# Attention in 64-wide array tiles for the state and the inter product, ordered two units deep

## The chip, the cores and the metric

The kernel runs on one core of a Trainium2 chip. The metric is the time of one execution on the device in microseconds; the median of three runs stands for a kernel. The profile and the trace are of one further execution, taken by the hardware profiler. TensorE (PE in the rows; PEld is its weight load) does the matmuls, VectorE is DVE, ScalarE is ACT, GpSimd is POOL, and SyncE is SP, which issues most DMAs.

## What is computed

Three stages follow each other: a decayed linear attention, a dense two-layer network with a squared ReLU, and a network of eight experts with one expert per token. The change is in the first. Cut to what matters (`block` splits the sequence; the result does not depend on its length, and the kernel uses 128 where the reference uses 64):

```
q, k, v: (2 batches, 8 heads, 768, 64);  lam: one decay per head, about 0.97 to 0.99
for each block b of the sequence:
    intra = (qb @ kb^T * Dmask) @ vb            # Dmask[i, j] = lam ** (i - j) for i >= j, else 0
    inter = (qb * lam ** (i + 1)) @ kv_state
    out[b] = intra + inter
    kv_state = lam ** block * kv_state + (kb * lam ** (block - 1 - i))^T @ vb
x = out as (1536 tokens, 512);  x = (relu(x @ w_in) ** 2) @ w_out;  then the experts
```

## The kernel before, in words

There are 12 units n = 0 to 11: six blocks of 128 tokens for each of two batches, the batches alternating. A unit holds all eight heads, as four pairs g of two heads r; a pair fills 128 partitions with 2 x 64 head dimensions. Every engine has its own program, and semaphores alone tie them together. The order is written out by hand; nothing is planned by a scheduler.

What PE does for a unit, in float32 (`T`, `qk` and so on are short names of this text):
- T: `unit_T` transposes q into bank 0 and k into bank 1, four 128x128 transposes each.
- qk: `unit_qk` makes the scores, eight matmuls on 64 array rows and 128 columns. Head r = 0 uses the upper rows and writes bank 2, head r = 1 the lower rows and bank 3.
- inter: four matmuls on the full array, one for each pair, of the state `kv` against the decayed queries `qdecT`, into bank 4. `kv` is 128x128 for each pair, and only its two diagonal 64x64 blocks are ever filled; the rest is zero.
- av: eight matmuls on 128 rows and 64 columns, v against the masked scores `sc`, added to bank 4; head r takes array columns and partitions 64r to 64r + 63.
- state: four matmuls on the full array, decayed k against v, into bank 5, 128x128 for each pair, of which DVE takes the two diagonal blocks.

The order on PE is T(n+1), inter(n), av(n), state(n), qk(n+1). ACT copies k (`kT`) and the high part of the result (`x` part 0, rounded to float32r). DVE copies q (`qT`), makes `qdecT`, makes the low part of `x`, adds the new state to the decayed old one in two instructions of 64 partitions, and masks the scores in two instructions (`mask_part`). POOL makes `kdec` and `kvdec` for each unit. q, k and v arrive by three DMAs of 256 KB per unit into four slots; SP issues the loads for a slot when the state product of its last unit is done (`state_mm`). The decay mask `dmask` is made by a DMA round trip through DRAM at the start.

After unit 10, PE runs the first up-projection of the dense network, `up(0, 0)`, ahead of av(11). The dense network then keeps PE busy: tile kt of `w_in` and `w_out` arrives in `raw_in` and `raw_out`, ACT and DVE split it into two float32r parts (`split_in`, `split_out`), and PE takes 12 matmuls up and 12 down for each kt.

Of the kernel before, what the change touches and what calls it, by code (L numbers as in the profile page):

```python
# [25 lines left out]
def build(nc, q, k, v, lam, w_in, w_out, w_gate, w_ogate, w1, w2, out):  # L26
# [34 lines left out]
    with ExitStack() as ctx:  # L61
# [61 lines left out]
        qdecT = take("qdecT", [P, 2, PAIRS, C])  # L123
# [3 lines left out]
        kvdec = take("kvdec", [P, B, PAIRS, P])  # L127
# [81 lines left out]
        bank = [ctx.enter_context(nc.psum_tensor(f"bank{i}", [P, 512], F32)) for i in range(8)]  # L209
# [40 lines left out]
        def diag(t, r):  # L250
            return t[r * D:(r + 1) * D, :, r * D:(r + 1) * D]
# [4 lines left out]
        def _(sp):  # L256
            def load(i, sl, a):
                u, b = sl // B, sl % B
# [4 lines left out]
            def load_unit(i, sl):  # L263
                for a in range(3):
                    load(i, sl, a)

            sp.dma_start(lam_sb[:, :], lam.rearrange("(o h) -> o h", o=1).broadcast_to([P, H])).then_inc(lam_in, 16)
            load(0, 0, 0)
            load(0, 0, 1)
            load(0, 0, 2)  # L270
# [3 lines left out]
            load(0, 1, 0)  # L274
            load(0, 1, 1)
# [4 lines left out]
            load(0, 1, 2)  # L280
            load_unit(0, 2)
            load_unit(0, 3)
            sp.dma_start(wg[:, :, 0:E], w_gate.rearrange("(j p) e -> p j e", p=P),
                         allow_slow_non_contiguous=True).then_inc(wg_in, 16)
            sp.dma_start(wg[:, :, E:2 * E], w_ogate.rearrange("(j p) e -> p j e", p=P),
                         allow_slow_non_contiguous=True).then_inc(wg_in, 16)
# [3 lines left out]
            with sp.Fori(1, NC // U) as i:  # L290
                for sl in range(U * B):

                    sp.wait_ge(state_mm, U * B * (i - 1) + sl + 1)
                    load_unit(i, sl)

            def load_in(kt):
                if kt >= 2:
                    sp.wait_ge(wlo_in, kt - 1)
                sp.dma_start(raw_in[:, kt % 2, :, :], w_in.rearrange("(j p) f -> p j f", p=P)[:, :, kt * P:(kt + 1) * P]
                             ).then_inc(raw_in_in[kt % 2], 16)  # L300
# [6 lines left out]
            load_in(0)  # L307
            load_in(1)
            for kt in range(KT):
                load_out(kt)  # L310
                if kt + 2 < KT:
                    load_in(kt + 2)
# [46 lines left out]
        def _(pool):  # L359
# [42 lines left out]
            def decay(i, first, last):  # L402
                for sl in range(U * B):
                    if last and sl >= B:
                        continue
                    n = U * B * i + sl
                    b = sl % B
                    pool.wait_ge(k_in[sl], 16 * (i + 1))
                    if not (first and sl < B):
                        pool.wait_ge(state_mm, n - 1)  # L410
                    else:
                        pool.wait_ge(mask_in, 16 * (P // SK))
                        pool.wait_ge(tables_ok, 1)
                    nc.gpsimd.tensor_tensor(kdec[:, b, :, :], qkv[:, sl, 1, :].rearrange("p (h d) -> p h d", h=H),
                                            dmask[:, :, C - 1].unsqueeze(2).broadcast_to([P, H, D]),
                                            ALU.mult).then_inc(kdec_ok, 1)
                    if not (first and sl < B):
                        pool.wait_ge(kv_ok, n - 1)
                    nc.gpsimd.tensor_tensor(kvdec[:, b, :, :], kv[:, b, :, :],
                                            lpow_c[:, :].unsqueeze(2).broadcast_to([P, PAIRS, P]),  # L420
                                            ALU.mult).then_inc(kvdec_ok, 1)

            pool.wait_ge(kv_zero, 1)
            decay(0, True, False)
            with pool.Fori(1, NC // U - 1) as i:
                decay(i, False, False)
            decay(NC // U - 1, False, True)


# [43 lines left out]
        def _(act):  # L473
            def before_last():

                split_in(0)
                split_in(1)
                act.wait_ge(wg_in, 32)
                nc.scalar.copy(wg_parts[:, :, 0, :], wg[:, :, :]).then_inc(wghi_ok, 1)

            def attend(i, first, last):
                for sl in range(U * B):
                    n = U * B * i + sl
                    b = sl % B
                    if last and sl == U * B - 1:
                        before_last()
                    if not (last and sl == U * B - 1):

                        act.wait_ge(k_tr, n + 2)
                        if not (first and sl == 0):  # L490
                            act.wait_ge(qk_ok, n)
                        nc.scalar.copy(kT[:, 1 - b], heads(1)).then_inc(kT_ok, 1)  # L492
                    act.wait_ge(av_ok, n + 1)
                    nc.scalar.copy(x[:, i, 0, :, sl * P:(sl + 1) * P], heads(4)).then_inc(xhi_ok, 1)

            act.wait_ge(k_tr, 1)
            nc.scalar.copy(kT[:, 0], heads(1)).then_inc(kT_ok, 1)
            attend(0, True, False)
            with act.Fori(1, NC // U - 1) as i:
                attend(i, False, False)  # L500

            def split_in(kt):
                act.wait_ge(raw_in_in[kt % 2], 16 * (kt // 2 + 1))
                nc.scalar.copy(win[:, kt, 0, :, :], raw_in[:, kt % 2, :, :]).then_inc(whi_in, 1)
# [32 lines left out]
            def mlp(blk, first, last):  # L537
                for kt in range(KT):
# [14 lines left out]
                    if first:  # L553
                        split_out(kt)
                    elif kt in (2, 4, 6, 8):
# [14 lines left out]
            attend(NC // U - 1, False, True)  # L570
# [81 lines left out]
        def _(dve):  # L652
# [34 lines left out]
            def q_part(n, b, free):  # L687

                dve.wait_ge(q_tr, n + 1)
                if free:  # L690
                    dve.wait_ge(qk_ok, n - 1)
                nc.vector.tensor_copy(qT[:, b], heads(0)).then_inc(qT_ok, 1)
                if free:
                    dve.wait_ge(inter_ok, n - 1)
                nc.vector.tensor_tensor(qdecT[:, b], heads(0), qpow[:, :, :], ALU.mult).then_inc(qdec_ok, 1)

            def mask_part(n, b, free):
                dve.wait_ge(qk_ok, n + 1)
                if free:
                    dve.wait_ge(av_ok, n - 1)  # L700
                for r in range(2):
                    last = nc.vector.tensor_tensor(sc[:, b, r], heads(2 + r),  # L702
# [4 lines left out]
            def before_last():  # L707
                split_in(1)
                dve.wait_ge(wghi_ok, 1)
                nc.vector.tensor_tensor(wg_parts[:, :, 1, :], wg[:, :, :], wg_parts[:, :, 0, :].bitcast(F32),  # L710
                                        ALU.subtract).then_inc(wglo_ok, 1)

            def attend(i, first, last):
                for sl in range(U * B):
                    n = U * B * i + sl
                    b = sl % B
                    end = last and sl == U * B - 1
                    if end:
                        before_last()
                    if not end:  # L720
                        q_part(n + 1, 1 - b, not (first and sl == 0))
                    dve.wait_ge(xhi_ok, n + 1)
                    nc.vector.tensor_tensor(x[:, i, 1, :, sl * P:(sl + 1) * P], heads(4),
                                            x[:, i, 0, :, sl * P:(sl + 1) * P].bitcast(F32),
                                            ALU.subtract).then_inc(xlo_ok, 1)
                    if not (last and sl >= B):
                        dve.wait_ge(state_mm, n + 1)
                        dve.wait_ge(kvdec_ok, n + 1)
                        dve.wait_ge(inter_ok, n + 1)
                        for r in range(2):  # L730
                            ins = nc.vector.tensor_tensor(diag(kv[:, b], r), diag(heads(5), r),
                                                          diag(kvdec[:, b], r), ALU.add)
                        ins.then_inc(kv_ok, 1)
                    if last and sl == U * B - 2:
                        split_in(0)
                    if not end:
                        mask_part(n + 1, 1 - b, not (first and sl == 0))
# [5 lines left out]
            with dve.Fori(1, NC // U - 1) as i:  # L743
                attend(i, False, False)
# [535 lines left out]
```

## Time and profile before

| | |
|---|---|
| median of three runs | 573.14 us (572.42 to 575.93) |
| the profiled execution, its own time | 571.83 us |
| its span in the trace | 570.1 us |
| attention, up to the start of up(0, 1) | 74.84 us of the span |
| PE busy in the span | 548.1 us (96%) |

The span leaves 1.7 us around it to the execution's own time. Only the first 75 us of the span are attention; the rest is the two networks. In the rows an engine's name stands before the line of the kernel; "x16" counts instructions. A float32 matmul shows as two records, so eight matmuls show as x16. Of a merged row in the timeline the first figure is the start and the second the length until the end of its last instruction.

### The profile page before, as it was taken

The numbers are of one execution on the slowest core, as the hardware profiler recorded it, in microseconds if no ns is written. First come the engines' busy times: TensorE is split into PE (matmuls) and PEld (weight loads), VectorE is DVE, ScalarE is ACT, GpSimd is POOL, SyncE is SP. The second block draws the span as 40 slices with busy tenths as digits, with TensorE's granted clock in tenths as the row PEclk, the third lists the DMA queues.
The fourth block names the chain that finished last, engine by engine and source line by source line (L and its number), as shares of the span: only waits on it lengthen the run. The fifth ranks groups of instructions, "written<-read, shape, count | busy, mean of one in ns | idle before, by whom it ended". The sixth has DMA issues, their size and how long they took to land.

```text
span 570.1 us, 9273 instructions
## 1 busy us (share of the span) xinstructions
PE 548.1 (96%) x2971; PEld 454.2 (80%) x2972; DVE 265.6 (47%) x417; ACT 220.7 (39%) x346; POOL 62.0 (11%) x76
## 2 busy tenths in 40 slices
PE   7899999999999999999999995899999999999994
PEld 6789888888888887888887884788888888888883
DVE  4787764444333222224453348528144537871110
ACT  1222253443332222224343336237255748862221
POOL 2544000000000000000000000311112111221100
PEclk9999999999999999999999997899999999999999
DMA  8987343333020000042212217717338466931000
GB/s 163 203 179 148 90 131 110 78 108 93 18 75 1 0 1 1 1 149 108 74 37 79 104 41 292 238 41 248 111 93 287 156 230 224 331 118 37 25 18 2
DMA packets 68240, 63.34 MB, mean 111 GB/s; under 512 B 41231, under 2 KB 50447, under 8 KB 68178
## 3 DMA queue, kind: packets, MB, share of 16 engines
q1 hardware_dynamic: 65570, 55.36, 32.9%
q0 software_dynamic: 2640, 7.61, 4.0%
q8 instruction: 15, 0.25, 0.2%
q14 instruction: 15, 0.12, 0.1%
HBM read 56.40 MB, written 7.60 MB: 112 GB/s over the span
## 4 chain that ended last, share of the span: by engine, by line
PE 92%; DVE 3%; DMA 2%; issue 1%; ACT 1%; SPq 0%; POOL 0%; DVEq 0%; ACTq 0%; POOLq 0%
PE bank L1020 23%; PE bank L1099 23%; PE bank L1238 16%; PE bank L1225 15%; PE bank L983 6%; PE bank L1055 2%; PE bank L1005 2%; PE bank L1064 2%; PE bank L1044 2%; PE bank L1109 1%; DMA dmask<-decay_rows 1%; DMA lam_sb<-in_lam 1%; DMA decay_rows<-zrow 0%; DVE wexp L777 0%; DVE zrow L673 0%
## 5 line engine op out<-in xcount | busy, mean ns | idle before, releaser
L1020 PE MATMUL bank<-x,win 128*128 (+1 forms) x576 | 139.1, 392 | 0.0
L1099 PE MATMUL bank<-wout,hsplit 128*128 128x512 f32 x576 | 137.4, 389 | 0.0
L1099 PEld LDWEIGHTS bank<-wout,hsplit 128*128 128x128 f32 x576 | 108.1, 188 | 22.5
L1020 PEld LDWEIGHTS bank<-x,win 128*128 128x128 f32 x576 | 107.2, 188 | 22.5 <-issue 0.2
L1238 PE MATMUL bank<-wexp,h2T 128*128 x384 | 96.0, 399 | 0.0
L1225 PE MATMUL bank<-wexp,xsT 128*128 x384 | 94.2, 394 | 0.8 <-DVE xsT L942 0.8
L1225 PEld LDWEIGHTS bank<-wexp,xsT 128*128 128x128 f32 x384 | 70.8, 188 | 15.0 <-issue 1.0
L1238 PEld LDWEIGHTS bank<-wexp,h2T 128*128 128x128 f32 x384 | 70.1, 188 | 13.3
L792 DVE TENSOR_TENSOR hsplit<-sq_h,hsplit 128x512 fp32r<-128x512 f32 x48 | 33.2, 693 | 82.3 <-ACT hsplit L552 82.1
L942 DVE TENSOR_TENSOR h2T<-bank,h2T 128x512 fp32r<-128x512 f32 x32 | 22.1, 692 | 96.9 <-ACT h2T L626 73.6
L552 ACT CAST hsplit<-sq_h 128x512 fp32r<-128x512 f32 x48 | 29.8, 621 | 87.8 <-PE bank L1099 84.0
L787 DVE TENSOR_TENSOR sq_h<-bank,relu_h 128x512 f32<-128x512 f32 x48 | 33.2, 691 | 63.0 <-ACT relu_h L543 63.0
L937 DVE TENSOR_TENSOR wexp<-raw_e,wexp 128x1024 f32 x48 | 56.4, 1221 | 10.2 <-ACT wexp L535 9.8
L543 ACT ACTIVATE relu_h<-bank 128x512 f32<-128x512 f32 x48 | 28.7, 598 | 72.7 <-PE bank L1020 72.7
L431 POOL DMA_INDIRECT xs<-x_rows,slot_tok x17 | 19.3, 1133 | 304.7 <-DVE slot_tok L911 299.9
L535 ACT CAST wexp<-raw_e 128x1024 f32 x48 | 48.4, 1049 | 8.8 <-issue 8.7
L454 POOL DMA_INDIRECT out<-y,slot_tok x16 | 18.1, 1130 | 166.3 <-ACT y L645 166.3
L645 ACT ACTIVATE y<-bank,slot_scale 128x512 f32<-128x512 f32 x16 | 11.0, 689 | 41.7 <-PE bank L1238 41.7
L983 PEld LDWEIGHTS bank<-ident,h 128*128 128x128 f32 x128 | 15.6, 140 | 5.8 <-ACT h L622 2.2
L983 PE MATMUL bank<-ident,h 128*128 128x128 f32 x128 | 19.5, 274 | 0.1
L702 DVE TENSOR_TENSOR sc<-bank,dmask 128x512 f32<-128x512 f32 x24 | 15.5, 686 | 6.9 <-DMA dmask<-decay_rows 5.9
L492 ACT COPY kT<-bank 128x512 f32<-128x512 f32 x11 | 6.4, 586 | 31.3 <-PE bank L983 31.3
(149 smaller groups left out, 439.5 us busy)
## 6 DMA issues: line engine op xcount, KB each, us to landing
raw_e<-in_moe_w SPq DMA_DIRECT2D x64, 512.0 KB, 4.9
raw_in<-in_moe_w_in SPq DMA_DIRECT2D x16, 256.0 KB, 3.2
raw_out<-in_moe_w_out SPq DMA_DIRECT2D x16, 256.0 KB, 2.8
qkv<-in_q SPq DMA_DIRECT2D x12, 256.0 KB, 3.5
qkv<-in_k SPq DMA_DIRECT2D x12, 256.0 KB, 4.4
qkv<-in_v SPq DMA_DIRECT2D x12, 256.0 KB, 4.5
x_rows<-y_sb SPq DMA_DIRECT2D x12, 256.0 KB, 2.2
dmask<-decay_rows SPq DMA_DIRECT2D x4, 128.0 KB, 3.4
```

Of the source, the lines that this page charges most:

```text
L535: nc.scalar.copy(wexp[:, bass.ds(e % 2, 1), i, 0, :], raw_e[:, i:i + 1, :]).then_inc(ehi, 1)
L543: nc.scalar.activation(relu_h[:, :], bank[kt % 2][:, :], ACT.Relu).then_inc(relu_ok, 1)
L552: nc.scalar.copy(hsplit[:, kt % 2, 0, :], sq_h[:, :]).then_inc(hhi_ok, 1)
L787: nc.vector.tensor_tensor(sq_h[:, :], bank[kt % 2][:, :], relu_h[:, :], ALU.mult).then_inc(sq_ok, 1)
L792: nc.vector.tensor_tensor(hsplit[:, kt % 2, 1, :], sq_h[:, :], hsplit[:, kt % 2, 0, :].bitcast(F32), ALU.subtract).then_inc(hlo_ok, 1)
L937: nc.vector.tensor_tensor(buf[:, :, 1, :], raw_e[:, i:i + 1, :], buf[:, :, 0, :].bitcast(F32), ALU.subtract).then_inc(elo, 1)
L942: nc.vector.tensor_tensor(dst, src, hi.bitcast(F32), ALU.subtract).then_inc(done, 1)
L983: last = nc.tensor.transpose(bank[bk][:, g * P:(g + 1) * P], src[:, g * P:(g + 1) * P], ident[:, :])
L1020: last = nc.tensor.matmul(bank[kt % 2][:, :], win[:, kt, a, j, :], x[:, blk, c, j, :], start=(j == 0 and (a, c) == THREE[0]), stop=(j == J ...
L1099: last = nc.tensor.matmul(bank[4 + r][:, :], hsplit[:, kt % 2, a, r * P:(r + 1) * P], wout[:, kt, c, :], start=(kt == 0 and (a, c) == THRE ...
L1225: ins = nc.tensor.matmul(bank[1 + half][:, :], xsT[:, a, j, :], wts[:, :, j, c, lo:lo + HALF].rearrange("p o f -> p (o f)"), start=(j == 0 ...
L1238: ins = nc.tensor.matmul(bank[5][:, :], h2T[:, a, kt, :], wts[:, :, J + kt // 2, c, lo:lo + DM].rearrange("p o f -> p (o f)"), start=(kt = ...
```

## The change

- The state is kept as 64x64 blocks: `kv` and `kvdec` are half as wide. inter becomes eight matmuls on 64x64 tiles, two array rows halves r by two column halves c. Two banks (4 and 5) take the rows halves, and the partitions the column halves, so the head order of `x` changes: row c*64+d of tile j is head 4c + j, and `w_in` is loaded in that order by two DMAs of 128 KB in place of one.
- state becomes eight matmuls on 128 rows and 64 columns with 64 moving columns, into bank 6; DVE adds it to the old state in one instruction of 128 partitions.
- av stays eight matmuls on 128x64, over banks 4 and 5; qk stays.
- The order on PE is T(n+2), qk(n+1), inter(n), state(n), av(n). The decayed queries have four buffers, not two. Three batches of DVE and ACT work are reordered alike. The copy of q goes from DVE to ACT.
- SP loads q and k of a unit when the transposes and `kdec` of the slot's last unit are done, and v one unit later, when its state and av are done. The first v is issued behind the decay mask, and the third unit's q and k behind it.
- The gate weights `wg` are loaded at kt = 2 of the first block and split at its kt = 14, no longer at the end of attention.
- The loops over units are written out in full.

Layout and SP:

```diff
-        kv = take("kv", [P, B, PAIRS, P])
+        kv = take("kv", [P, B, PAIRS, D])
...
+        def mixed():
+            return banks[:, 4:6, 0:2 * C].rearrange("p k (m c) -> p m k c", m=2)
...
+            def load_qk(n):
+                if n >= U * B:
+                    sp.wait_ge(q_tr, n - U * B + 1)
+                    sp.wait_ge(k_tr, n - U * B + 1)
+                    sp.wait_ge(kdec_ok, n - U * B + 1)
+                load(n, 0)
+                load(n, 1)
+
+            def load_v(n):
+                if n >= U * B:
+                    sp.wait_ge(state_mm, n - U * B + 1)
+                    sp.wait_ge(av_ok, n - U * B + 1)
+                load(n, 2)
...
+            load_qk(0)
             sp.wait_ge(zrow_ok, 1)
...
+            load_qk(1)
             sp.wait_ge(skew_out, 16)
...
                 sp.dma_start(dmask[g * SK:(g + 1) * SK, :, :], skewed).then_inc(mask_in, 16)
...
+            load_v(0)
+            load_qk(2)
+            load_v(1)
...
+            for n in range(3, NU):
+                load_qk(n)
+                load_v(n - 1)
+                if n == NU - 1:
+                    load_in(0)
+            load_v(NU - 1)
             load_in(1)
             for kt in range(KT):
+                if kt == 2:
+                    sp.dma_start(wg[:, :, 0:E], w_gate.rearrange("(j p) e -> p j e", p=P),
...
+                for c in range(2):
+                    rows = w_in.rearrange("(c j d) f -> c d j f", c=2, d=D)[c, :, :, kt * P:(kt + 1) * P]
+                    sp.dma_start(raw_in[c * D:(c + 1) * D, kt % 2, :, :], rows).then_inc(raw_in_in[kt % 2], 16)
```

ACT (`x_hi` waits for av; `q_back` and `k_back` copy q and k):

```diff
+            for n in range(NU):
+                if n >= 1:
+                    x_hi(n - 1)
+                if n + 2 < NU:
+                    q_back(n + 2)
+                    k_back(n + 2)
+                else:
+                    split_in(n + 2 - NU)
```

DVE (`x_lo` waits for `x_hi`, `q_decay` for `q_back`, `mask_part` for qk):

```diff
+            def state_back(n):
+                b = n % B
+                dve.wait_ge(state_mm, n + 1)
+                dve.wait_ge(kvdec_ok, n + 1)
+                dve.wait_ge(inter_ok, n + 1)
+                nc.vector.tensor_tensor(kv[:, b, :, :], bank[6][:, 0:PAIRS * D].rearrange("p (g d) -> p g d", g=PAIRS),
+                                        kvdec[:, b, :, :], ALU.add).then_inc(kv_ok, 1)
...
+            for n in range(NU):
+                if n >= 1:
+                    x_lo(n - 1)
+                if n + 2 < NU:
+                    q_decay(n + 2)
+                if n + 1 < NU:
+                    mask_part(n + 1)
+                if n < NU - B:
+                    state_back(n)
+                else:
+                    split_in(n + 2 - NU)
```

PE:

```diff
+            def unit_inter(n):
+                pe.wait_ge(qdec_ok, n + 1)
+                if n >= B:
+                    pe.wait_ge(kv_ok, n - B + 1)
+                if n:
+                    pe.wait_ge(xlo_ok, n)
+                for m in range(2):
+                    for r in range(2):
+                        rows = slice(r * D, (r + 1) * D)
+                        for c in range(2):
+                            g = 2 * c + m
+                            last = nc.tensor.matmul(banks[c * D:(c + 1) * D, 4 + r, m * C:(m + 1) * C], kv[rows, n % B, g, :],
+                                                    qdecT[rows, n % (U * B), g, :],
+                                                    start=(m == 0), stop=False, skip_group_check=True)
+                last.then_inc(inter_ok, 1)
+
+            def unit_state(n):
...
+                for g in range(PAIRS):
+                    for r in range(2):
+                        h = 2 * g + r
+                        last = nc.tensor.matmul(banks[r * D:(r + 1) * D, 6, g * D:(g + 1) * D], kdec[:, b, h, :],
+                                                qkv[:, sl, 2, h * D:(h + 1) * D], start=True, stop=True)
...
+            unit_T(0)
+            unit_T(1)
+            unit_qk(0)
+            for n in range(NU):
+                if n + 2 < NU:
+                    unit_T(n + 2)
+                if n + 1 < NU:
+                    unit_qk(n + 1)
+                else:
+                    up(0, 0, True)
+                unit_inter(n)
+                if n < NU - B:
+                    unit_state(n)
+                unit_av(n)
```

## Rows read from the trace of the kernel before

**Rows 1.** The page's first part: busy time of each engine, share, instructions.

```profile
PE 548.1 (96%) x2971; PEld 454.2 (80%) x2972; DVE 265.6 (47%) x417; ACT 220.7 (39%) x346; POOL 62.0 (11%) x76
```

**Rows 2.** The chain that ended last, by engine, as shares of the span.

```profile
PE 92%; DVE 3%; DMA 2%; issue 1%; ACT 1%; SPq 0%; POOL 0%; DVEq 0%; ACTq 0%; POOLq 0%
```

**Rows 3.** Windows: attention's steady part, busy time and instructions by engine, clock, DMA.

```profile
core 0: us, PE busy (x) PEld busy (x) DVE busy (x) ACT busy (x) POOL busy (x), PEclk, DMA share, GB/s
20.00:68.00 48.00, 48.00 (x527) 43.08 (x527) 37.25 (x67) 11.13 (x19) 15.48 (x16) 1.00 0.75 158
```

**Rows 4.** Timeline of PE over one unit: start, length, group.

```profile
24.53 1.09 PE L983 MATMUL bank<-ident,qkv 128*128 128x128 f32 x8
25.46 1.06 PE L1044 MATMUL bank<-qdecT,kv 128*128 128x128 f32 x8
26.45 1.09 PE L1055 MATMUL bank<-sc,qkv 128*64 128x128 f32 x16
27.47 1.16 PE L1064 MATMUL bank<-qkv,kdec 128*128 128x128 f32 x8
28.56 1.16 PE L1005 MATMUL bank<-qT,kT 64*128 64x128 f32 x16
29.65 0.55 PE L983 MATMUL bank<-ident,qkv 128*128 128x128 f32 x3
```

**Rows 5.** The end of a qk phase, cut by two windows: what is left.

```profile
24.10 0.50 PE L1005 MATMUL bank<-qT,kT 64*128 64x128 f32 x6
24.32 0.28 PE L1005 MATMUL bank<-qT,kT 64*128 64x128 f32 x2
```

**Rows 6.** Groups by line and form, 20 to 68 us: count, busy us, mean ns.

```profile
L731 DVE TENSOR_TENSOR kv<-bank,kvdec 64x256 f32<-64x256 f32 x18 | 7.5, 417 | 0.1
L692 DVE COPY qT<-bank 128x512 f32<-128x512 f32 x10 | 6.8, 681 | 0.0
L723 DVE TENSOR_TENSOR x<-bank,x 128x512 fp32r<-128x512 f32 x9 | 6.2, 692 | 9.7 <-ACT x L494 9.7
L492 ACT COPY kT<-bank 128x512 f32<-128x512 f32 x10 | 5.9, 586 | 26.1 <-PE bank L983 26.1
```

**Rows 7.** Timeline of the start: what waited for which transfer, and PE's phases.

```profile
12.84 1.86 PE L1044 MATMUL bank<-qdecT,kv 128*128 128x128 f32 x8
14.77 1.29 DVE L702 TENSOR_TENSOR sc<-bank,dmask 128x512 f32<-128x512 f32 x2 [5.86 <-DMA dmask<-decay_rows]
16.20 1.09 PE L1055 MATMUL bank<-sc,qkv 128*64 128x128 f32 x16 [1.50 <-DVE sc L702]
18.32 1.16 PE L1005 MATMUL bank<-qT,kT 64*128 64x128 f32 x16
```

**Rows 8.** Windows: the start's saturated DMA, and the fall and rise of the clock.

```profile
14.50:18.40 3.90, 2.40 (x28) 1.94 (x26) 2.93 (x5) 0.59 (x1) 3.42 (x4) 1.00 1.33 216
346.00:349.00 3.00, 1.08 (x9) 0.68 (x8) 1.63 (x7) 1.67 (x4) 0.00 (x0) 1.00 0.80 263
355.00:359.30 4.30, 4.30 (x62) 4.11 (x60) 3.63 (x20) 2.05 (x3) 2.40 (x3) 0.51 0.19 56
```

**Rows 9.** Timeline of PE from the last units into the dense network.

```profile
70.00 1.13 PE L1044 MATMUL bank<-qdecT,kv 128*128 128x128 f32 x8 [0.41 <-DVE x L723]
70.89 2.99 PE L1020 MATMUL bank<-x,win 128*128 128x512 f32 x12
73.81 1.09 PE L1055 MATMUL bank<-sc,qkv 128*64 128x128 f32 x16
74.84 5.76 PE L1020 MATMUL bank<-x,win 128*128 128x512 f32 x24
```

**Rows 10.** SP's own waits.

```profile
SPq L305 <- DVE wout L755: 61.9, 14, 6.2
```

**Rows 11.** Timeline of PE at small matmuls, 36 of 20 columns, and what follows.

```profile
357.00 1.13 PE L1200 MATMUL bank<-scale_in,in_slot 128*128 128x20 bf16 x36
357.98 1.52 PE L1074 MATMUL bank<-ident 128*128 128x128 f32 x6
```

More of the change, by code:

```diff
@@ L207, in build @@
         split_i = new("split_i", [1, LOOPT + 1], I32)
-        bank = [ctx.enter_context(nc.psum_tensor(f"bank{i}", [P, 512], F32)) for i in range(8)]
+        banks = ctx.enter_context(nc.psum_tensor("banks", [P, 8, 512], F32))
+        bank = [banks[:, i, :] for i in range(8)]
         def heads(b):
@@ L400, in _ @@
                            allow_small_or_imprecise_dtypes=True).then_inc(consts_ok, 1)
[L402 to L421, printed above, removed]
@@ L423, in _ @@
             pool.wait_ge(kv_zero, 1)
[L424 to L427, printed above, removed]
+            for n in range(NU - B):
+                decay(n)
             def gather(t):
@@ L473, in _, with q_back, k_back, x_hi @@
         def _(act):
[L474 to L500, printed above, removed]
+            def q_back(n):
+                act.wait_ge(q_tr, n + 1)
+                if n >= 2:
+                    act.wait_ge(qk_ok, n - 1)
+                nc.scalar.copy(qT[:, n % 2], heads(0)).then_inc(qT_ok, 1)
+            def k_back(n):
+                act.wait_ge(k_tr, n + 1)
+                if n >= 2:
+                    act.wait_ge(qk_ok, n - 1)
+                nc.scalar.copy(kT[:, n % 2], heads(1)).then_inc(kT_ok, 1)
+            def x_hi(n):
+                act.wait_ge(av_ok, n + 1)
+                nc.scalar.copy(x_unit(n, 0), mixed()).then_inc(xhi_ok, 1)
             def split_in(kt):
-                act.wait_ge(raw_in_in[kt % 2], 16 * (kt // 2 + 1))
+                act.wait_ge(raw_in_in[kt % 2], 32 * (kt // 2 + 1))
                 nc.scalar.copy(win[:, kt, 0, :, :], raw_in[:, kt % 2, :, :]).then_inc(whi_in, 1)
@@ L568, in mlp @@
                     nc.scalar.copy(y_sb[:, r, :], bank[4 + r][:, :]).then_inc(y_act, 1)
-            attend(NC // U - 1, False, True)
+            for n in range(2):
+                q_back(n)
+                k_back(n)
+            for n in range(NU):
[6 more added lines that the diff above has]
+                    split_in(n + 2 - NU)
+            x_hi(NU - 1)
             act.wait_ge(init_out, 16)
@@ L685, in _, with q_decay, mask_part @@
             dve.wait_ge(tables_ok, 1)
[L687 to L697, printed above, removed]
+            def q_decay(n):
+                dve.wait_ge(qT_ok, n + 1)
+                if n >= U * B:
+                    dve.wait_ge(inter_ok, n - U * B + 1)
+                nc.vector.tensor_tensor(qdecT[:, n % (U * B)], heads(0), qpow[:, :, :], ALU.mult).then_inc(qdec_ok, 1)
+            def mask_part(n):
                 dve.wait_ge(qk_ok, n + 1)
-                if free:
+                if n >= 2:
                     dve.wait_ge(av_ok, n - 1)
                 for r in range(2):
-                    last = nc.vector.tensor_tensor(sc[:, b, r], heads(2 + r),
+                    last = nc.vector.tensor_tensor(sc[:, n % 2, r], heads(2 + r),
                                                    dmask[:, :, :].rearrange("p (g r) c -> p r g c", r=2)[:, r],
@@ L705, in mask_part @@
                 last.then_inc(masked, 1)
[L707 to L737, printed above, removed]
@@ L739, in _, with x_lo @@
-            q_part(0, 0, False)
-            dve.wait_ge(mask_in, 16 * (P // SK))
-            mask_part(0, 0, False)
-            attend(0, True, False)
-            with dve.Fori(1, NC // U - 1) as i:
-                attend(i, False, False)
+            def x_lo(n):
+                dve.wait_ge(xhi_ok, n + 1)
+                nc.vector.tensor_tensor(x_unit(n, 1), mixed(), x_unit(n, 0).bitcast(F32), ALU.subtract).then_inc(xlo_ok, 1)
+            def state_back(n):
[5 more added lines that the diff above has]
+                                        kvdec[:, b, :, :], ALU.add).then_inc(kv_ok, 1)
@@ L808, in mlp @@
                     nc.vector.tensor_copy(y_sb[:, r, :], bank[4 + r][:, :]).then_inc(y_dve, 1)
-            attend(NC // U - 1, False, True)
+            for n in range(2):
+                q_decay(n)
+            dve.wait_ge(mask_in, 16 * (P // SK))
+            mask_part(0)
+            for n in range(NU):
[9 more added lines that the diff above has]
+                    split_in(n + 2 - NU)
+            x_lo(NU - 1)
             mlp(0, True, False)
@@ L1004, in unit_qk @@
                         rows = slice(r * D, (r + 1) * D)
-                        last = nc.tensor.matmul(bank[2 + r][:, g * C:(g + 1) * C], kT[rows, b, g, :], qT[rows, b, g, :],
-                                                start=True, stop=True)
+                        last = nc.tensor.matmul(banks[:, 2 + r, g * C:(g + 1) * C], kT[rows, n % 2, g, :],
+                                                qT[rows, n % 2, g, :], start=True, stop=True)
                 last.then_inc(qk_ok, 1)
+            def unit_inter(n):
+                pe.wait_ge(qdec_ok, n + 1)
+                if n >= B:
+                    pe.wait_ge(kv_ok, n - B + 1)
+                if n:
+                    pe.wait_ge(xlo_ok, n)
[8 more added lines that the diff above has]
+                last.then_inc(inter_ok, 1)
@@ new lines, in unit_av @@
+            def unit_av(n):
+                sl = n % (U * B)
+                pe.wait_ge(v_in[sl], 16 * (n // (U * B) + 1))
+                pe.wait_ge(masked, n + 1)
+                for j in range(J):
+                    for c in range(2):
+                        h = J * c + j
+                        last = nc.tensor.matmul(banks[c * D:(c + 1) * D, 4 + j % 2, j // 2 * C:(j // 2 + 1) * C],
+                                                qkv[:, sl, 2, h * D:(h + 1) * D], sc[:, n % 2, h % 2, h // 2, :],
+                                                start=False, stop=(j >= J - 2), skip_group_check=True)
+                last.then_inc(av_ok, 1)
```

134 lines of the change are left out of this document (48 added, 86 removed).

## The prediction

> **What bounds the kernel now.** I read the page first: PE is busy for 96% of the span, no other engine for half of it [rows 1], and the chain of work that ended last lies on PE for 92% [rows 2]. A busy PE need not be a full one, so I went on to the stage that the change touches. In the windows of 20 to 68 us PE is busy for all 48.00 us at the full granted clock, DVE for 37.25, POOL for 15.48, ACT for 11.13, and the DMA engines are at 0.75 [rows 3]. The timeline shows one unit: T, inter, av, state, qk, and the next T 5.12 us after the first (24.53 to 29.65), phase touching phase [rows 4]. So attention costs what PE's instructions cost, and from 70.89 us on the dense network does too [rows 9]. A microsecond off PE's phases is a microsecond off the time, as long as nothing else comes late.
>
> **How PE's phases are priced.** From start to next start they are T 0.93, inter 0.99, av 1.02, state 1.09, qk 1.09 us [rows 4]. av and qk have sixteen records on half the array, inter and state eight on all of it, for nearly the same time: two half tiles run side by side. The step is in the cut windows: four records of qk, two side by side at a time, take 24.32 - 24.10 = 0.22 us, so 0.11 for a step [rows 5]. Every phase has eight steps, 0.88 us. The rest is 0.05, 0.11, 0.14, 0.21 and 0.21, together 0.72. It is smallest where the next phase keeps the tile shape (T to inter), so I read it as the cost of the four changes of shape, about 0.18 each.
>
> **The change, part by part.** *inter*, from eight steps to four: sixteen records on quarter tiles, if four run side by side as two do now. No row shows quarters; the nearest is the halves. Best, 4 x 0.11 = 0.44 less in each of 12 units; worst, only two side by side, nothing, or at qk's 68 ns a record some 0.1 more than now. I take four: rows and columns are each split now, in qk and in av, and each split works.
> *state*, from eight full steps to eight half-wide ones: sixteen records side by side in pairs, with 64 columns to load and 64 to stream where av has 64 and 128. If columns set the step it is 0.055, 0.44 less in each of 10 units; if the step has a floor, 0.11 and nothing. Small matmuls at the full clock are not shown, but 36 of 20 columns start within 357.98 - 357.00 = 0.98 us, 0.027 apart, with the clock near its lower level [rows 11, 8]. A pair would need 0.054. I take 0.44.
> *Shape changes*: T to qk to inter to state, none from state to av, one back to T. Four as now, no cost.
> Saved on PE: 12 x 0.44 + 10 x 0.44 = 9.7 us; the unit falls from 5.12 to 4.24.
>
> *The other engines* must keep to 4.24. DVE now spends 37.25 / 48 x 5.12 = 3.97 per unit [rows 3]; it loses the copy of q, 0.68, and one of two state instructions, 0.42 [rows 6]: 2.87. ACT has 1.19 and gains about 0.59 (as its copy of k): 1.78. POOL has 8 units in 15.48 us, 1.94 each, and loses a quarter. All have room. The new order adds waits at the heads of queues. ACT starts with `x_hi(n-1)`, which waits for av(n-1); behind it are the copies of q and k. DVE starts with `x_lo(n-1)`, which waits for ACT; behind it are `q_decay(n+2)` and `mask_part(n+1)`. That chain is 0.59 + 0.69 and some 0.15 of hand-over [rows 6], 1.43 us from the end of av(n-1); PE does T and qk, 2.0 us, before inter(n) needs it. Cost nothing; where T is missing, in units 10 and 11, only qk or up covers it, and there I count a loss of 0.7 for the last masks, `x_lo` and `split_in(0)`, against 0.41 now [rows 9]: +0.3.
>
> *Loads.* 786 KB per unit in 4.24 us is 185 GB/s; in the saturated start the queue moved 216 [rows 8], so 3.64 us per unit: enough. SP's `load_v(n-1)` waits for av, and `load_qk(n+1)` is queued behind it; both still run some two units ahead of need. `w_in` in two halves and the moved `wg` loads are issued where SP waits 61.9 us in 14 waits for the split of `w_out` [rows 10]; their splits fall into ACT's and DVE's idle time in the dense network. Without that cover it would be a DMA issue each, well below a microsecond in all. Nothing.
>
> *The start pays.* Unit 0 no longer finishes first: T(2) stands at the head of PE's queue, and with it qk(1), inter(0), state(0), av(0). Its q and k are behind v(0), behind the mask. The mask has landed at 14.77 [rows 7]; three loads of 262 KB at 216 GB/s, 1.21 us each, put k of unit 2 at 18.4, and half a T phase later, at 18.95, qk(1) starts. Before, it started at 18.32 with inter(0), av(0) and state(0) done and T(2) not [rows 7]. From there to up(0, 1) at 74.84 [rows 9] the old kernel takes 56.52 us. The new one has that, plus 0.99 + 1.02 + 1.09 - 0.93 = 2.17, less 9.7, plus 0.3: 49.3. 18.95 + 49.3 = 68.25, so up(0, 1) comes 74.84 - 68.25 = 6.6 us earlier, and with a dense PE behind it so does the end.
>
> *The clock.* The eight records of inter(0) at 12.84 took 1.86 us [rows 7], later 1.06 [rows 4]: the start runs at the lower of the two levels, and PE came up to the higher one, 2.4 GHz, before av(0) at 16.20 although it then idled for 1.5 us [rows 7]. In the new order PE has only half of T(2) between about 14.6 and 18.4. The stretch 346 to 349, where PE was busy 1.08 of 3.00 us, is followed by the lower level, and PE was still there for 4.30 us of dense work at 0.51 [rows 8]. If the same happens here, dense work at half speed for that long gives 4.30 / 2 = 2.15 us back. Bounds: 0, and about twice that if the rise comes a stretch later. I take 2.15.
>
> **The sum.** Against the profiled execution: 571.83 - 6.6 + 2.15 = 567.4 us. That execution is 1.3 us under the median of 573.14 and within its runs (572.42 to 575.93). I add nothing for this: the scatter of the start's clock may be what sets the old runs apart, and the new kernel has been charged in full for it.
>
> **Rivals.** *Only pairs.* Quarter tiles run two at a time. For: no row shows four, and all that the trace shows is pairs. Against: both splits work by themselves. inter saves nothing: 567.4 + 5.3 = 572.7 us.
> *state keeps its step*, since loading its weights or a fixed cost sets it. For: av loads equally many columns in 0.11. Against: the small matmuls. 567.4 + 4.4 = 571.8 us.
> *A floor for each record*, the rival on the slower side. Its place is PE's issue: av's sixteen records take 1.02 us, 64 ns each, qk's 68 [rows 4], and if that is a floor on matmuls, neither new phase gets under 1.02. Nothing is saved, the start's 3.1 us (2.17, 0.3 and the 0.63 of the later qk(1)) and the clock's 2.15 are paid: 571.83 + 5.3 = 577.1 us. It decides from the point where the two phases together save less than 5.3 of the 9.7 us, 0.48 of 0.88 per unit. Against: records 0.027 apart [rows 11]. The Trainium skill, "TensorE: Matmul & The Clock Gate", section "Wait — 56ns, not 53.3ns?", names such a bound, about 62 ns of sequencer time per matmul when hardware decoding is off; by it the time would be this rival's. The rows just named speak against its being in force here.
> *A long fall of the clock*: twice the price, 569.6 us.
>
> **How the numbers follow.** Forecast 0.60, only pairs 0.12, state keeps its step 0.11, a floor for each record 0.10, a long fall 0.07. The forecast's own range is 565.2 (no fall of the clock) to 570. The whole range must reach the two rivals near 572 and some of their scatter, but not the floor: 565 to 573.5. One per cent, 5.7 us, is about what a measurement of this kernel can tell from no change; the forecast lies at that edge, 567.4. Half of it counts as faster by over 1%, and a little for a start cheaper than I made it: 0.38. Slower by over 1%, over 578.9, needs the floor and a late clock: 0.06. Within 1%: 0.56.
>
> **What would show it.** Right: in the timeline of a middle unit inter's sixteen records at about 0.6 us from start to next start, state's at 0.55 to 0.65, the unit at 4.24, PE without idle time; at the start PE idle until about 18.4 with k of unit 2 as the releaser, and the phases after it at double length for some microseconds; up(0, 1) near 70 us. Wrong: inter or state at 1.0 us or more; idle time on PE released by DVE's `x_lo` or mask or by a load in the middle units; a start that runs at the full clock (then 565.2); a late `w_in` tile in the first block.

## The result and the profile after

The changed kernel takes 566.32 us in the median of four runs (566.18 to 567.01), the kernel before 572.78 us in the median of four (571.59 to 575.93): 6.5 us less. The ratio, which is not taken from the two medians, is 0.9875, with a 95% interval of 0.9847 to 0.9903. The profiled execution took 566.23 us, with a span of 564.5 us, 5.6 us under that of before in both. I had forecast 567.4 us.

On the page PE is as busy as it was [rows 1], with fewer microseconds, and the chain of waits still lies on it [rows 2]; in its list by line a load of k is new, with 1%:

```profile
PE 539.8 (96%) x3147; PEld 443.9 (79%) x3148; DVE 254.2 (45%) x395; ACT 226.4 (40%) x358; POOL 56.9 (10%) x76
PE 90%; DVE 3%; DMA 2%; issue 1%; ACT 1%; ACTq 1%; SPq 0%; POOL 0%; DVEq 0%; POOLq 0%
```

The windows (busy time by engine, granted clock, DMA share, GB/s) answer to [rows 3]; the first five are the start, the last the steady part:

```profile
5.00:10.00 5.00, 1.28 (x8) 0.84 (x8) 2.95 (x8) 1.17 (x2) 0.00 (x0) 0.79 0.61 129
10.00:14.50 4.50, 3.40 (x19) 2.67 (x21) 0.69 (x1) 1.17 (x2) 0.00 (x0) 0.50 1.15 219
14.50:18.00 3.50, 2.11 (x13) 1.41 (x12) 1.29 (x2) 0.21 (x1) 3.21 (x4) 0.50 1.33 220
18.00:22.00 4.00, 4.00 (x42) 3.27 (x44) 1.67 (x3) 0.96 (x2) 0.00 (x0) 0.55 1.33 217
22.00:26.00 4.00, 4.00 (x72) 3.38 (x69) 2.50 (x5) 1.65 (x3) 1.63 (x2) 1.00 1.33 223
25.00:60.00 35.00, 35.00 (x614) 29.66 (x612) 24.57 (x43) 13.27 (x25) 11.40 (x14) 1.00 0.89 191
```

From 25 to 60 us PE is busy for all 35.00 us, so the new waits at the heads of DVE's and ACT's queues never reach it. From 10 to 22 us the clock is at its lower level for the most part.

The timeline of PE, one whole unit and the start of the next (start, length, group), answers to [rows 4]:

```profile
23.30 1.09 PE L980 MATMUL banks<-ident,qkv 128*128 128x128 f32 x8
24.32 1.16 PE L1003 MATMUL banks<-qT,kT 64*128 64x128 f32 x16
25.41 0.67 PE L1018 MATMUL banks<-qdecT,kv 64*64 64x128 f32 x16
26.01 0.69 PE L1032 MATMUL banks<-qkv,kdec 128*64 128x64 f32 x16
26.52 1.04 PE L1043 MATMUL banks<-sc,qkv 128*64 128x128 f32 x16
27.50 1.09 PE L980 MATMUL banks<-ident,qkv 128*128 128x128 f32 x8
```

T takes 1.02 from start to next start, qk 1.09, inter 0.60, state 0.51, av 0.98: a unit of 4.20 us where it was 5.12. The same phases cut by narrow windows, as in [rows 5], give the step:

```profile
25.68 0.40 PE L1018 MATMUL banks<-qdecT,kv 64*64 64x128 f32 x8
25.79 0.29 PE L1018 MATMUL banks<-qdecT,kv 64*64 64x128 f32 x4
...
26.29 0.40 PE L1032 MATMUL banks<-qkv,kdec 128*64 128x64 f32 x8
26.41 0.29 PE L1032 MATMUL banks<-qkv,kdec 128*64 128x64 f32 x4
```

Four records of inter go in 0.11 us, four quarter tiles side by side. Four of state go in 0.12, two pairs: 0.06 for a pair, where a pair of qk takes 0.11 [rows 5].

The start (timeline of PE) answers to [rows 7], the end of attention to [rows 9]:

```profile
13.26 2.08 PE L1003 MATMUL banks<-qT,kT 64*128 64x128 f32 x16
16.64 2.33 PE L980 MATMUL banks<-ident,qkv 128*128 128x128 f32 x8 [1.29 <-DMA qkv<-in_q]
18.90 2.08 PE L1003 MATMUL banks<-qT,kT 64*128 64x128 f32 x16
20.91 0.97 PE L1018 MATMUL banks<-qdecT,kv 64*64 64x128 f32 x16
21.81 0.69 PE L1032 MATMUL banks<-qkv,kdec 128*64 128x64 f32 x16
22.32 1.05 PE L1043 MATMUL banks<-sc,qkv 128*64 128x128 f32 x16
...
62.71 0.67 PE L1018 MATMUL banks<-qdecT,kv 64*64 64x128 f32 x16 [0.41 <-DVE x L714]
64.41 3.02 PE L1059 MATMUL banks<-x,win 128*128 128x512 f32 x12
68.98 5.74 PE L1059 MATMUL banks<-x,win 128*128 128x512 f32 x24
```

PE waits for q of unit 2 until 16.64 (its weight load then for k, until 17.85), T(2) and qk(1) run at about double length, and unit 0 is done at 23.30. up(0, 1) starts at 68.98, 5.86 us earlier than before; the span is 5.6 us shorter, so nearly all of the gain that is there at the end of attention arrives.

### The profile page after: what moved, and what is told of

The parts are those of the page before. It is cut to its first block, busy times and chain, and to the rows that moved or that the text cites. A ratio compares the mean times of both kernels' runs of the same rounds, so it can differ in the third digit from the quotient of the medians.

```text
span 564.5 us, 9599 instructions
## 1 busy us (share of the span) xinstructions
PE 539.8 (96%) x3147; PEld 443.9 (79%) x3148; DVE 254.2 (45%) x395; ACT 226.4 (40%) x358; POOL 56.9 (10%) x76
## 4 chain that ended last, share of the span: by engine, by line
PE 90%; DVE 3%; DMA 2%; issue 1%; ACT 1%; ACTq 1%; SPq 0%; POOL 0%; DVEq 0%; POOLq 0%
PE banks L1059 23%; PE banks L1098 23%; PE banks L1237 16%; PE banks L1224 14%; PE banks L980 6%; PE banks L1003 2%; PE banks L1043 2%; PE banks L1018 1%; PE banks L1032 1%; DMA qkv<-in_k 1%; PE banks L1108 1%; DMA lam_sb<-in_lam 1%; DMA decay_rows<-zrow 0%; DVE wexp L755 0%; DVE zrow L682 0%
## 5 line engine op out<-in xcount | busy, mean ns | idle before, releaser
L1059 PE MATMUL banks<-x,win 128*128 (+1 forms) x576 | 139.1, 392 | 0.0
L1098 PE MATMUL banks<-wout,hsplit 128*128 128x512 f32 x576 | 137.4, 389 | 0.0
L1098 PEld LDWEIGHTS banks<-wout,hsplit 128*128 128x128 f32 x576 | 108.1, 188 | 22.5
L1059 PEld LDWEIGHTS banks<-x,win 128*128 128x128 f32 x576 | 107.2, 188 | 22.7 <-DVE win L727 0.3
L1237 PE MATMUL banks<-wexp,h2T 128*128 x384 | 96.0, 399 | 0.0
L1224 PE MATMUL banks<-wexp,xsT 128*128 x384 | 94.2, 394 | 0.6 <-DVE xsT L939 0.6
L1224 PEld LDWEIGHTS banks<-wexp,xsT 128*128 128x128 f32 x384 | 70.8, 188 | 14.7 <-issue 0.7
L1237 PEld LDWEIGHTS banks<-wexp,h2T 128*128 128x128 f32 x384 | 70.0, 188 | 13.5 <-issue 0.2
L765 DVE TENSOR_TENSOR sq_h<-banks,relu_h 128x512 f32<-128x512 f32 x48 | 33.2, 691 | 62.6 <-ACT relu_h L538 62.6
L934 DVE TENSOR_TENSOR wexp<-raw_e,wexp 128x1024 f32 x48 | 56.4, 1221 | 11.0 <-ACT wexp L530 10.8
L538 ACT ACTIVATE relu_h<-banks 128x512 f32<-128x512 f32 x48 | 28.7, 598 | 72.4 <-PE banks L1059 72.4
```

Source lines behind the costliest of these rows:

```text
L538: nc.scalar.activation(relu_h[:, :], bank[kt % 2][:, :], ACT.Relu).then_inc(relu_ok, 1)
L765: nc.vector.tensor_tensor(sq_h[:, :], bank[kt % 2][:, :], relu_h[:, :], ALU.mult).then_inc(sq_ok, 1)
L934: nc.vector.tensor_tensor(buf[:, :, 1, :], raw_e[:, i:i + 1, :], buf[:, :, 0, :].bitcast(F32), ALU.subtract).then_inc(elo, 1)
L1059: last = nc.tensor.matmul(bank[kt % 2][:, :], win[:, kt, a, j, :], x[:, blk, c, j, :], start=(j == 0 and (a, c) == THREE[0]), stop=(j == J ...
L1098: last = nc.tensor.matmul(bank[4 + r][:, :], hsplit[:, kt % 2, a, r * P:(r + 1) * P], wout[:, kt, c, :], start=(kt == 0 and (a, c) == THRE ...
L1224: ins = nc.tensor.matmul(bank[1 + half][:, :], xsT[:, a, j, :], wts[:, :, j, c, lo:lo + HALF].rearrange("p o f -> p (o f)"), start=(j == 0 ...
```

## The experiments

Theory: the smaller tiles give the whole gain, and the order two units deep costs at the start. Main rival: the order lets the smaller tiles show. All ratios are to the kernel before, run on the same chip.

| kernel | median us (runs) | ratio (95% interval) | up(0, 1) starts at, us |
|---|---|---|---|
| before | 573.34 beside e1 to e4, 573.38 beside e5 and e6, 572.47 beside e7 | 1 | 74.84 |
| changed | 566.32 (566.18 to 567.01) | 0.9875 (0.9847 to 0.9903) | 68.98 |
| e1: new tiles, old order | 564.17 (563.59 to 565.48) | 0.9842 (0.9810 to 0.9873) | 66.80 |
| e2: old tiles, new order | 576.82 (576.04 to 577.27) | 1.0054 (1.0032 to 1.0075) | 78.78 |
| e3: changed, state undone | 572.68 (571.91 to 573.39) | 0.9987 (0.9968 to 1.0006) | 75.29 |
| e4: changed, start filled | 565.34 (564.52 to 565.82) | 0.9855 (0.9823 to 0.9886) | 67.90 |
| e5: e1, start filled | 562.55 (562.33 to 563.17) | 0.9807 (0.9784 to 0.9830) | 65.19 |
| e6: changed, inter twice | 572.42 (571.10 to 573.43) | 0.9984 (0.9967 to 1.0001) | 74.06 |
| e7: before, start filled | 571.74 (571.22 to 572.60) | 0.9982 (0.9966 to 0.9998) | 74.79 |

e1 to e4 ran side by side, e5 and e6 side by side; the changed kernel ran apart from all of them. So a small difference between two of the groups is read from the last column too: the start of up(0, 1) in each kernel's one trace, where attention ends.

**e1, the new tiles in the old order.** ACT and DVE follow suit.

```diff
             unit_T(0)
-            unit_T(1)
             unit_qk(0)
             for n in range(NU):
-                if n + 2 < NU:
-                    unit_T(n + 2)
+                if n + 1 < NU:
+                    unit_T(n + 1)
+                unit_inter(n)
+                if n + 1 == NU:
+                    up(0, 0, True)
+                unit_av(n)
+                if n < NU - B:
+                    unit_state(n)
                 if n + 1 < NU:
                     unit_qk(n + 1)
...
```

> The new tiles in the old order, one unit deep: T(n+1), inter(n), av(n), state(n), qk(n+1), with DVE and ACT in the old order too; loads and layout stay as changed. My theory (the tiles pay, the two-deep order only costs at the start): the unit stays at 4.20 us, unit 0 is finished before T(2), PE does not stand idle until 18 us, and the time falls below the changed kernel's 566.3, to about 563.3 (8.9 us of smaller phases from 18.3 us on, against 74.84). The rival (the two-deep order is what lets the smaller phases show, because av, the copies, the state and the masks form a ring): PE waits for masks or for the low part of x in every unit, the unit is well over 4.3 us, and the time is 566.5 or more.

It takes 564.17 us, 2.2 under the changed kernel, and no run of the one reaches a run of the other; up(0, 1) starts 2.2 us earlier too. The timeline of PE at the start and from one T to the next, then the window of the steady part:

```profile
15.63 1.98 PE L1040 MATMUL banks<-sc,qkv 128*64 128x128 f32 x16 [1.55 <-DVE sc L705]
17.36 1.10 PE L1029 MATMUL banks<-qkv,kdec 128*64 128x64 f32 x16
18.39 1.90 PE L1000 MATMUL banks<-qT,kT 64*128 64x128 f32 x16
...
24.42 1.09 PE L977 MATMUL banks<-ident,qkv 128*128 128x128 f32 x8
28.62 1.09 PE L977 MATMUL banks<-ident,qkv 128*128 128x128 f32 x8
...
66.80 5.53 PE L1056 MATMUL banks<-x,win 128*128 128x512 f32 x23
```

```profile
25.00:60.00 35.00, 35.00 (x603) 30.44 (x603) 23.98 (x43) 14.36 (x26) 10.33 (x13) 1.00 0.92 193
```

The unit is 4.20 us here too, with PE busy for 35.00 of 35.00. The rival is out: the order one unit deep already covers every hand-over. The phases av(0), state(0) and qk(1) still ran at the lower clock (1.73 us from av to state, where 0.92 is usual), which is why it stays 0.9 above my 563.3.

**e2, the old tiles in the new order.** inter and state on the full array, the block-diagonal state, the result in bank 4 alone; three buffers of `qdecT`.

```diff
+                for g in range(PAIRS):
+                    last = nc.tensor.matmul(banks[:, 4, g * C:(g + 1) * C], kv[:, n % B, g, :], qdecT[:, n % 3, g, :],
+                                            start=(g == 0), stop=False, skip_group_check=True)
...
+                for g in range(PAIRS):
+                    last = nc.tensor.matmul(banks[:, 6, g * P:(g + 1) * P],
+                                            kdec[:, b, 2 * g:2 * g + 2, :].rearrange("p h d -> p (h d)"),
+                                            qkv[:, sl, 2, g * P:(g + 1) * P], start=True, stop=True)
```

> The old tiles (full-array inter and state, block-diagonal state, bank 4 alone for the result) in the new order with the new loads; three buffers of decayed queries instead of four. My theory: the unit is 5.12 us as before and the start is paid for, so it is slower than before by the 3.1 us that I gave the start and some 1.5 us of lower clock: 576 to 578. The rival (the order hides something and brings part of the gain): 571 or less.

It is slower than the kernel before, 576.82 us. The timeline of PE:

```profile
19.40 1.80 PE L1005 MATMUL banks<-qT,kT 64*128 64x128 f32 x16
21.13 1.16 PE L1016 MATMUL banks<-qdecT,kv 128*128 128x128 f32 x8
22.13 1.06 PE L1027 MATMUL banks<-qkv,kdec 128*128 128x128 f32 x8
23.11 1.10 PE L1039 MATMUL banks<-sc,qkv 128*64 128x128 f32 x16
24.14 1.10 PE L982 MATMUL banks<-ident,qkv 128*128 128x128 f32 x8
...
29.26 1.09 PE L982 MATMUL banks<-ident,qkv 128*128 128x128 f32 x8
...
78.78 3.50 PE L1055 MATMUL banks<-x,win 128*128 128x512 f32 x14
```

The unit is 29.26 - 24.14 = 5.12 us, so nothing is hidden, and what is lost lies at the start: up(0, 1) comes 3.9 us later than before, where I had charged 3.1 and some 1.5 for the clock. By the medians the order alone costs 3.5 us with the old tiles (576.82 against 573.34 beside it) and 2.2 with the new ones, and the tiles alone give 9.2 us in the old order and 10.5 in the new one. By the starts of up(0, 1) it is 3.9 and 2.2, and 8.0 and 9.8. The new loads and ACT's copy of q are in e2 as well, so the gain is the tiles'.

**e3, state undone.** The changed kernel with e2's four state matmuls; DVE takes the diagonal blocks in two instructions.

```diff
-                nc.vector.tensor_tensor(kv[:, b, :, :], bank[6][:, 0:PAIRS * D].rearrange("p (g d) -> p g d", g=PAIRS),
-                                        kvdec[:, b, :, :], ALU.add).then_inc(kv_ok, 1)
+                for r in range(2):
+                    rows = slice(r * D, (r + 1) * D)
+                    last = nc.vector.tensor_tensor(kv[rows, b, :, :], heads(6)[rows, :, r * D:(r + 1) * D], kvdec[rows, b, :, :], ALU.add)
+                last.then_inc(kv_ok, 1)
```

> The changed kernel with the state product on the full array again (four matmuls of 128 columns, DVE takes the diagonal blocks in two instructions); inter stays on quarter tiles. My theory: the state phase returns from 0.51 to about 1.09 us and one more change of tile shape comes in, 0.6 to 0.8 us for each of 10 units: 572 to 574. The rival (inter's quarters carry the gain and the state is covered elsewhere): 566 to 569.

It takes 572.68 us. The timeline of PE:

```profile
26.09 0.67 PE L1020 MATMUL banks<-qdecT,kv 64*64 64x128 f32 x16
26.68 1.16 PE L1032 MATMUL banks<-qkv,kdec 128*128 128x128 f32 x8
27.77 1.09 PE L1044 MATMUL banks<-sc,qkv 128*64 128x128 f32 x16
28.80 1.09 PE L982 MATMUL banks<-ident,qkv 128*128 128x128 f32 x8
...
75.29 5.79 PE L1060 MATMUL banks<-x,win 128*128 128x512 f32 x24
```

State takes 1.09 again and av 1.03, 0.05 more with a change of shape ahead of it. So state is worth 572.68 - 566.32 = 6.4 us, and inter the rest, 576.82 - 572.68 = 4.1. By the starts of up(0, 1) it is 6.3 for state (75.29 - 68.98) and 3.5 for inter (78.78 - 75.29): the other 0.6 of inter's 4.1 is not seen in attention.

**e6, inter twice.** The first time into columns 256 to 511 of banks 4 and 5, which nothing reads.

```diff
+                for m in range(2):
+                    for r in range(2):
+                        rows = slice(r * D, (r + 1) * D)
+                        for c in range(2):
+                            g = 2 * c + m
+                            nc.tensor.matmul(banks[c * D:(c + 1) * D, 4 + r, (2 + m) * C:(3 + m) * C], kv[rows, n % B, g, :],
+                                                    qdecT[rows, n % (U * B), g, :],
+                                                    start=True, stop=True, skip_group_check=True)
```

> The changed kernel with every inter product computed twice, the first time into columns of banks 4 and 5 that nothing reads; the result is the same. It prices eight more quarter-tile matmuls without a change of tile shape. Theory (four quarter tiles run side by side, 0.105 us for four records): 0.42 us for each of 12 units, 5.0 us: 571.4. The rival (two at a time, or 64 ns for each record): 0.84 to 1.0 us for each unit, 576.4 to 578.6. If DVE or the loads covered part of it, less than 5 us.

It takes 572.42 us, 6.1 more than the changed kernel. The timeline of PE:

```profile
24.69 1.16 PE L1003 MATMUL banks<-qT,kT 64*128 64x128 f32 x16
29.33 1.16 PE L1003 MATMUL banks<-qT,kT 64*128 64x128 f32 x16
74.06 5.79 PE L1067 MATMUL banks<-x,win 128*128 128x512 f32 x24
```

The unit is 4.64 us, 0.44 more: sixteen quarter records cost 27 ns each, four side by side. At up(0, 1) that is 74.06 - 68.98 = 5.1 us, as expected, and DVE or the loads hide none of it. The other microsecond comes later, in the routing between the two networks, where PE stands idle part of the time. Windows (PE busy, granted clock, DMA), first of the changed kernel, then of this one:

```profile
345.80:356.10 10.30, 7.24 (x82) 0.50 0.48 164
```

```profile
349.60:363.30 13.70, 8.26 (x85) 0.50 0.57 192
```

In the profiled executions the lower clock lasted 10.3 us in the one and 13.7 in the other. I take this for the missing microsecond; no run was made for it. The nine traces agree: behind the start of up(0, 1) the span goes on for 495.3 to 495.6 us in the five that have the shorter stretch, and for 495.9 to 496.7 in the four that have the longer one (e2, e4, e6 and e7). What decides between the two is open. So a difference of up to a microsecond between two medians need not come from attention.

**e4, the start of the changed kernel filled.** `keep_clock(count)`, which the kernel before has too, multiplies the identity that many times into a bank that nothing reads then. Here it stands where PE was idle.

```diff
             unit_T(0)
+            keep_clock(12)
             unit_T(1)
             unit_qk(0)
+            keep_clock(6)
```

> The changed kernel with idle PE time at the start filled by matmuls on the identity into an unused bank: 12 between T(0) and T(1), 6 between qk(0) and T(2). My theory (the lower clock from the start's idle time costs what lies between 17.9 and 21.6 us of the changed kernel's trace): the phases of unit 0 run at full speed, qk(1) takes 1.1 us instead of 2.0, and the time falls by about 1.7 us to 564.6. The rival (the start is bound by the arrival of q and k, and the clock costs nothing there): 566.3, or more where the filling delays T(1).

It takes 565.34 us. The timeline of PE and the windows:

```profile
18.43 0.66 PE L980 MATMUL banks<-ident,qkv 128*128 128x128 f32 x4 [0.44 <-DMA qkv<-in_k]
19.02 1.16 PE L1003 MATMUL banks<-qT,kT 64*128 64x128 f32 x16
20.11 0.67 PE L1018 MATMUL banks<-qdecT,kv 64*64 64x128 f32 x16
```

```profile
14.50:18.00 3.50, 3.49 (x30) 3.03 (x28) 1.29 (x2) 0.08 (x1) 2.79 (x4) 0.78 1.35 218
18.00:22.00 4.00, 3.57 (x68) 3.12 (x68) 2.33 (x4) 1.17 (x2) 0.88 (x2) 1.00 1.32 220
```

qk(1) takes 1.09 us instead of 2.01, with the clock at full from 18 us. Of the 1.7 us expected 1.0 came (1.1 at the start of up(0, 1)): here k of unit 2 was transposed 0.6 us later than in the changed kernel (18.43 against 17.85, from a narrower cut of the group at 16.64).

**e5, e1 with the start filled.** To e1's order come `keep_clock(8)` behind qk(0) and `keep_clock(4)` behind inter(0).

```diff
             unit_qk(0)
+            keep_clock(8)
...
                 unit_inter(n)
+                if n == 0:
+                    keep_clock(4)
```

> The new tiles in the old order, with idle PE time at the start filled by matmuls on the identity into an unused bank: 8 after qk(0), 4 after inter(0). My theory (the start's phases from 15.6 to 20.0 us of the unfilled kernel ran at the lower clock): they run at full speed, which is worth 1 to 2 us: 562.2 to 563.2. The rival (in this order the mask and the loads set the start, and the clock costs nothing): 564.2, or a little more for the filling.

It takes 562.55 us, the fastest of all, and 10.8 us under the kernel before beside it. Windows:

```profile
10.00:15.00 5.00, 3.66 (x40) 2.89 (x39) 0.41 (x1) 1.17 (x2) 0.20 (x1) 1.00 1.19 217
15.00:20.00 5.00, 3.97 (x68) 3.65 (x72) 3.70 (x8) 1.28 (x3) 4.66 (x6) 1.00 1.34 220
```

The clock is at full throughout, and the filling is worth 1.6 us against e1, at the start of up(0, 1) too (65.19 against 66.80).

**e7, the kernel before with the start filled.** `keep_clock(2)` behind T(0), `keep_clock(5)` behind inter(0).

```diff
+                    if first and sl == 0:
+                        keep_clock(5)
...
             unit_T(0, 0, True)
+            keep_clock(2)
             unit_qk(0, 0, True)
```

> The kernel before, with idle PE time of its start filled by matmuls on the identity into an unused bank: 2 after T(0), 5 after inter(0). It asks whether the clock of the start is also in the old kernel's times and their scatter. My theory (the profiled run, in which PE reached the higher clock at 14.5 us, was one of the better ones, and the others start slower): the median falls by 1 to 2 us to about 571.5 to 572.3 and the runs lie closer together than the 571 to 576 of the kernel before. The rival (the old scatter has another cause): median and scatter stay, 573.4, or get a little longer by the filling.

571.74 us against 572.47 beside it: 0.7 us, less than the 1 to 2 expected, with an interval that just leaves out no change. The runs lie within 1.4 us, where those of the kernel before lie within 4.1 (571.54 to 575.66): none of its 12 runs is over 572.6, of the 17 beside it 8 are. Its trace shows no gain: up(0, 1) starts at 74.79, against 74.84 before. The five matmuls behind inter(0) ran at the lower clock there, and with them av(0) had to wait until 16.09, though DVE was done with the mask at 15.70:

```profile
13.81 2.34 PE L1076 MATMUL bank<-ident 128*128 128x128 f32 x10
```

So the filled start cuts off the upper end of the old scatter. That it does so by the clock is likely and not shown: the one trace of the kernel before is of an execution of 571.83 us, and there is none of one at 573 or 575.

## Why the prediction was right

**PE's steps.** Right in kind: a unit of 4.20 us against 4.24, with inter at 0.60 and state at 0.51 (forecast about 0.6, and 0.55 to 0.65). Four quarter tiles run side by side, by trace and by e6. The saving was mis-sized in both terms: inter 4.1 us by e2 against e3 (3.5 by the starts of up(0, 1)) where I had 5.3, state 6.4 by e3 against the changed kernel (6.3) where I had 4.4. The two errors cancel: the sum is 10.5 (9.8) against 9.7, and that it came so close is luck. My reading of the changes of shape was too even. From e2 to e3 inter fell from 1.00 to 0.59, but the state behind it, which there has another shape, rose from 0.98 to 1.09. From e3 to the changed kernel state, which now runs into av without a change, fell by 0.58 and not 0.44, and av by 0.05. T grew from 0.93 to 1.02; another shape follows it now.

**The other engines.** Right: no idle time on PE in the steady part. At the end PE waits 0.41 us for the low part of x, as it did before. Of the 0.3 that I had added there PE shows about 0.1: its weight load waits 0.3 for the split of `w_in`, and av(10) takes 1.10 us to the next start, where av(11) takes 1.02.

**The start.** Right in its place: T(2) holds back unit 0, and qk(1) started at 18.90 where I had 18.95. But k of unit 2 arrived 0.55 us earlier than forecast (17.85), and the lower clock used that up in T(2).

**The clock.** Right that it falls, somewhat too dear. From T(2)'s second half at 17.85 to the end of unit 0 at 23.30 are 5.45 us; at the phase lengths of later units it would be 0.55 + 1.09 + 0.60 + 0.51 + 0.98 = 3.73. So 1.7 us, of which 0.5 is in T(2). I took 2.15, all of it behind the start of qk(1), and there it cost 1.2 (4.40 us from 18.90 to 23.30, against 3.18). In e4, with the clock at full there, 1.0 came back in the median.

**The sum.** up(0, 1) came at 68.98 where I had 70.4 (68.25 and the clock's 2.15), and the time 1.1 us under the forecast. Of these 1.4 us 0.9 is the cheaper clock; the other 0.4 is that the rest from qk(1) on takes 48.9 us (50.08 less 1.22) where I had 49.3. I had put 0.56 on a change within 1% and 0.38 on faster by more, with the forecast at that edge; the ratio of 0.9875 lies beyond it, with 0.99 still in its interval. I added nothing for the median of before, which lay 1.3 above its profiled run; e7, where that scatter shrinks with the start filled, makes this plausible and does not show it.

**The rivals.** Only pairs, state keeping its step and a floor for each record are out by the cut rows and by e6 (27 ns a record). The long fall did not come: the clock is at full from 22 us. The floor's mechanism was not there, but its price was about right: e2, which saves nothing on the tiles, takes 576.82 us where I had put a change that saves nothing at 577.1. What was not among my rivals is that the new order is not needed at all: I had priced its start as the cost of the change, and e1 shows that it could have been left out.

## What to carry to other kernels

Price a phase by its steps and not by its records: here two half tiles or four quarter tiles went in one step of 0.11 us, and two half tiles with 64 columns in 0.06. A change of tile shape had a price as well, 0.05 to 0.11 us where it could be read from one phase (av 1.03 against 0.98, T 1.02 against 0.93, state 1.09 against 0.98), so it can pay to put phases of one shape together. When a change has two parts, ask of the one that is there to help the other (here an order two units deep) whether the first needs it: where PE was busy all through before and after, the order hid nothing and only moved unit 0 behind loads that had not arrived. Idle time at a start cost twice here, by itself and by the clock of the microseconds behind it (1.7 us).

## What the hardware showed that was not expected

In the changed kernel the clock was at its higher level early and fell before T(1): the window of 5 to 10 us has a mean of 0.79, that of 10 to 14.5 has 0.50. With eighteen matmuls on the identity qk(1) ran at full speed in e4, though the clock had fallen there too on the way (0.78 in the window of 14.5 to 18 us); with twelve it was at full from 10 us on in e5. With idle time filled the runs of the kernel before also came closer together, 1.4 us in place of 4.1.

The clock column does not always show the level. In the trace of the kernel before it reads 1.00 from 5 to 14.5 us, while qk(0) at 8.24 took 2.08 us, where e7's took 1.16, and inter(0) at 12.84 took 1.86, later 1.06 (the third figure from the end is the clock):

```profile
12.60:14.50 1.90, 1.90 (x11) 1.86 (x9) 0.00 (x0) 0.59 (x1) 0.00 (x0) 1.00 1.17 206
```

There the lengths of the phases tell the level. And the low stretch between the two networks has two lengths in the nine traces, 10.3 and 13.7 us, and the longer one goes with 0.3 to 1.5 us more of the span behind attention.
